# Attention, token mixing and gating in one kernel: four sinks with constant masks, an early second pair, theta split in quarters, first maxima ahead of the remaining rests

## The edit

The room for sinks falls from 32 to 4 columns, so that a tile's scores have 260 columns instead of 288. The biases are made from constants; the limits are still loaded and compared, later, and decide whether a general way is run that the given inputs do not need. The bias of the tiles 2 to 5 goes away, since all of their sinks are always kept. The first pair's q and k come in two parts, each with its own semaphore; the second pair has its own buffers and is loaded without waiting for the first pair's rests. Theta's weights are loaded behind pair 2 and split in quarters behind the pairs 3 to 6. VectorE takes the maxima of the tiles 0 and 1 before it makes the rests of the second part.

```diff
-SINKS = 32
+SINKS = 4
...
+K_ROOM = -(-4 * K_COLS // 32) * 32
...
+        q_raw_1 = at("q_raw1", xt_at + 2 * ROWS * 4, [P, SEQ], F32)
+        k_raw_1 = at("k_raw1", xt_at + 2 * ROWS * 4 + 3072, [P, K_COLS], F32)
...
-            load_qk(0, 0)
+            for part, (q_cols, k_cols) in enumerate(zip(FIRST_Q, FIRST_K)):
+                sp.dma_start(q_raw[:, q_cols], q_t[0, 0, :, q_cols]).then_inc(s_qk_first[part], 16)
+                sp.dma_start(k_raw[:, k_cols], k_t[0, 0, :, k_cols]).then_inc(s_qk_first[part], 16)
             load_v(0, 0)
+            sp.dma_start(q_raw_1[:, :], q_t[1, 0, :, :]).then_inc(s_qk_1, 16)
+            sp.dma_start(k_raw_1[:, :], k_t[1, 0, :, :]).then_inc(s_qk_1, 16)
+            load_v(0, 1)
             sp.wait_ge(s_first_lo, 4)
-            load_qk(0, 1)
-            load_v(0, 1)
             load_tok(0)
             for no in range(2, 2 * PAIRS):
                 n, b = divmod(no, 2)
-                sp.wait_ge(s_split, 5 * (no - 1))
+                if no > 2:
+                    sp.wait_ge(s_split, 5 * (no - 1))
                 load_qk(n, b)
...
                 done = 5 * (no - 1)
-                pool.wait_ge(s_qk, 32 * no + 32)
-                if not (isinstance(no, int) and no == 1):
+                if no == 1:
+                    q, k = q_raw_1, k_raw_1
+                    pool.wait_ge(s_qk_1, 32)
+                else:
+                    q, k = q_raw, k_raw
+                    pool.wait_ge(s_qk, 32 * (no - 1))
                     pool.wait_ge(s_sc, 2 * TILES * (no - 1))
...
+            def split_theta(c):
+
+                pool.wait_ge(s_th_raw, 16)
+                pool.tensor_copy(th_hi[:, c, :], th_raw[:, c, :]).then_inc(s_th_w, 1)
+                pool.wait_ge(s_th_w, 2 * c + 1)
+                pool.tensor_tensor(th_lo[:, c, :], th_raw[:, c, :], th_hi[:, c, :].bitcast(F32),
+                                   ALU.subtract).then_inc(s_th_w, 1)
+
             v_steps(0, 0)
-            pool.dma_start(th_raw[:, :, :], w_theta.rearrange("(c p) n -> p c n", p=P)).then_inc(s_th_raw, 16)
             split_pair(1, 1)
             v_steps(1, 1)
             split_tok(0)
-            pool.wait_ge(s_th_raw, 16)
-            pool.tensor_copy(th_hi[:, :, :], th_raw[:, :, :]).then_inc(s_th_w, 1)
-            pool.wait_ge(s_th_w, 1)
-            pool.tensor_tensor(th_lo[:, :, :], th_raw[:, :, :], th_hi[:, :, :].bitcast(F32),
-                               ALU.subtract).then_inc(s_th_w, 1)
             for no in range(2, 2 * PAIRS - 1):
                 split_pair(no, no % 2)
                 v_steps(no, no % 2)
                 split_tok(no - 1)
+                if no == 2:
+                    pool.dma_start(th_raw[:, :, :], w_theta.rearrange("(c p) n -> p c n", p=P)).then_inc(s_th_raw, 16)
+                else:
+                    split_theta(no - 3)
...
-            act.wait_ge(s_qk, 32)
-            for q_cols, k_cols in zip(FIRST_Q, FIRST_K):
+            for part, (q_cols, k_cols) in enumerate(zip(FIRST_Q, FIRST_K)):
+                act.wait_ge(s_qk_first[part], 32)
...
+            dve.tensor_scalar(keep[:, :], col[:, :], float(SINKS), None, ALU.is_lt).then_inc(s_mask, 1)
...
-            dve.wait_ge(s_lims, 32)
-            dve.tensor_copy(words[:, :], lims_i[:, :]).then_inc(s_lims, 1)
...
-            dve.tensor_scalar(bias_1[:, :], turned[:, :], line[:, 3:4], -NEG, ALU.mult, ALU.add).then_inc(s_bias, 1)
...
+            dve.tensor_scalar(bias_0[:, :], keep[:, :], NEG, -NEG, ALU.mult, ALU.add).then_inc(s_bias, 1)
             dve.wait_ge(s_mask, 7)
...
+            dve.tensor_scalar(bias_1[:, :], turned[:, :], -NEG, None, ALU.add).then_inc(s_bias, 1)
+
+            def first_low(part):
...
-            for i in range(2):
-                maxima(i, i)
+            first_low(0)
+            maxima(0, 0)
+            maxima(1, 1)
+            first_low(1)
             pair(0, 0, True, False)
+            limits()
             pair(0, 1, False, False)
...
-                        elif part == 0:
-                            pe.matmul(s_ps[i % 2][:, h, P:FOLD], (bias_1 if i == 1 else bias_2)[rows, :],
+                        elif part == 0 and i == 1:
+                            pe.matmul(s_ps[1][:, h, P:FOLD], bias_1[rows, :],
                                       ident_b[rows, h * HD:h * HD + SINKS], start=False, stop=False)
...
-            pe.wait_ge(s_bias, 3)
+            pe.wait_ge(s_bias, 2)
```

More of the change, by code:

```diff
@@ L110, in attn_moe_gmlp @@
         k_raw = at("k_raw", o + 3072, [P, K_COLS], F32)
-        o += 3072 + 4 * K_COLS
+        q_raw_1 = at("q_raw1", xt_at + 2 * ROWS * 4, [P, SEQ], F32)
+        k_raw_1 = at("k_raw1", xt_at + 2 * ROWS * 4 + 3072, [P, K_COLS], F32)
+        assert 3072 + 4 * K_COLS <= 2 * ROWS * 4
+        o += 3072 + K_ROOM
         v_raw = [at(f"v_raw{b}", o + 3072 * b, [P, TILES, P], F32) for b in range(2)]
@@ L130, in attn_moe_gmlp @@
         bias_1 = at("bias_1", o + 256, [P, P], BF16)
-        bias_2 = at("bias_2", o + 512, [P, P], BF16)
-        o += 768
+        o += 512
         v_sink = [at(f"v_sink{b}", o + 512 * b, [P, P], F32) for b in range(2)]
@@ L136, in attn_moe_gmlp @@
         k_lo_1 = at("k_lo1", o, [P, K_COLS], F32R)
-        assert o + 4 * K_COLS <= stage_at, (o, stage_at)
+        assert o + K_ROOM <= stage_at, (o, stage_at)
         o = z_at + GT * DM * 4
@@ L143, in attn_moe_gmlp @@
         o += 12288
-        k_hi = [at(f"k_hi{b}", o + 4 * K_COLS * b, [P, K_COLS], F32R) for b in range(2)]
-        k_lo = [at("k_lo0", o + 8 * K_COLS, [P, K_COLS], F32R), k_lo_1]
-        assert o + 12 * K_COLS <= xt_at
+        k_hi = [at(f"k_hi{b}", o + K_ROOM * b, [P, K_COLS], F32R) for b in range(2)]
+        k_lo = [at("k_lo0", o + 2 * K_ROOM, [P, K_COLS], F32R), k_lo_1]
+        assert o + 3 * K_ROOM <= xt_at
         g_rel = at("g_rel", stage_at, [P, SEQ], F32)
@@ L171, in attn_moe_gmlp @@
         split_0 = z_at + GT * DM * 4
-        early = (split_0 + 6144, split_0 + 12288, split_0 + 12288 + 8 * K_COLS, v_d_at)
+        early = (split_0 + 6144, split_0 + 12288, split_0 + 12288 + 2 * K_ROOM, v_d_at)
         xth += [at(f"xth{4 + j}", early[2 * j], [P, KC, P], F32R) for j in range(2)]
@@ L230, in attn_moe_gmlp @@
         s_half_pi = sem("half_pi_made")
+        s_qk_first = [sem(f"first_qk_loaded{j}") for j in range(2)]
+        s_qk_1 = sem("second_qk_loaded")
         s_qk = sem("qk_loaded")
@@ L430, in split_pair @@
                 done = 5 * (no - 1)
-                pool.wait_ge(s_qk, 32 * no + 32)
-                if not (isinstance(no, int) and no == 1):
+                if no == 1:
[4 more added lines that the diff above has]
+                    pool.wait_ge(s_qk, 32 * (no - 1))
                     pool.wait_ge(s_sc, 2 * TILES * (no - 1))
-                pool.tensor_scalar(q_raw[:, :], q_raw[:, :], SCALE, 1.0, ALU.mult, ALU.mult).then_inc(s_split, 1)
-                pool.tensor_copy(k_hi[b][:, :], k_raw[:, :]).then_inc(s_split, 1)
+                pool.tensor_scalar(q[:, :], q[:, :], SCALE, 1.0, ALU.mult, ALU.mult).then_inc(s_split, 1)
+                pool.tensor_copy(k_hi[b][:, :], k[:, :]).then_inc(s_split, 1)
                 pool.wait_ge(s_split, done + 1)
-                pool.tensor_copy(q_hi[b][:, :], q_raw[:, :]).then_inc(s_split, 1)
+                pool.tensor_copy(q_hi[b][:, :], q[:, :]).then_inc(s_split, 1)
                 pool.wait_ge(s_split, done + 2)
-                pool.tensor_tensor(k_lo[b][:, :], k_raw[:, :], k_hi[b][:, :].bitcast(F32), ALU.subtract).then_inc(s_split, 1)
+                pool.tensor_tensor(k_lo[b][:, :], k[:, :], k_hi[b][:, :].bitcast(F32), ALU.subtract).then_inc(s_split, 1)
                 pool.wait_ge(s_split, done + 3)
-                pool.tensor_tensor(q_lo[b][:, :], q_raw[:, :], q_hi[b][:, :].bitcast(F32), ALU.subtract).then_inc(s_split, 1)
+                pool.tensor_tensor(q_lo[b][:, :], q[:, :], q_hi[b][:, :].bitcast(F32), ALU.subtract).then_inc(s_split, 1)
             def split_tok(tile):
@@ L770, in _ @@
             dve.wait_ge(s_mask, 4)
+            dve.tensor_tensor(keep[:, :], keep[:, :], tri_r[:, :], ALU.max).then_inc(s_mask, 1)
+            dve.wait_ge(s_mask, 5)
             dve.tensor_scalar(turned[:, :], col[:, :], line[:, 2:3], NEG, ALU.is_ge, ALU.mult).then_inc(s_mask, 1)
-            dve.wait_ge(s_lims, 32)
-            dve.tensor_copy(words[:, :], lims_i[:, :]).then_inc(s_lims, 1)
[L775 to L782, removed]
             dve.wait_ge(s_mask, 6)
-            dve.tensor_tensor(keep[:, :], keep[:, :], tri_r[:, :], ALU.max).then_inc(s_mask, 1)
+            dve.tensor_scalar(bias_0[:, :], keep[:, :], NEG, -NEG, ALU.mult, ALU.add).then_inc(s_bias, 1)
             dve.wait_ge(s_mask, 7)
-            dve.tensor_scalar(bias_1[:, :], turned[:, :], line[:, 3:4], -NEG, ALU.mult, ALU.add).then_inc(s_bias, 1)
[L787 to L793, removed]
+            dve.tensor_scalar(bias_1[:, :], turned[:, :], -NEG, None, ALU.add).then_inc(s_bias, 1)
```

(17 more changed lines are left out.)

## The program it belongs to

```python
B, H, S, D = q.shape                    # 2, 8, 768, 64; n_sink = 4, window = 128
scores = scale * np.matmul(q, k.transpose(0, 1, 3, 2))
is_sink = pos[None, :] < int(n_sink)
rel = pos[:, None] - pos[None, :]
in_window = (rel >= 0) & (rel < int(window))
scores = np.where(is_sink | in_window, scores, -1000000000.0)
a = np.exp(scores - np.max(scores, axis=-1, keepdims=True))
a = a / (np.sum(a, axis=-1, keepdims=True) + 1e-09)
x = np.matmul(a, v)                     # then reshaped to (2, 768, 512)
...
theta = x @ w_theta
y = w_tok_r @ (x * cos(theta)) + w_tok_i @ (x * sin(theta))
u = x + y
x = u + np.maximum(u @ w_ch, 0.0)
...
return (u * (w_spatial @ v_n + b_spatial)) @ w_out
```

## The kernel as it stood

| what | before |
| --- | --- |
| median of 3 runs | 449.95 us (449.92 to 450.73) |
| the profiled execution: its own time, its span | 450.39 us, 448.5 us |
| TensorE busy (matmul) | 430.1 us, 96% |
| VectorE, GpSimd, ScalarE busy | 228.8, 189.0, 168.9 us |
| ScalarE's first rounding of q starts | 6.82 us |
| first score product starts | 11.04 us |
| GpSimd splits pair 1 | 18.81 to 25.21 us |
| GpSimd splits theta's weights | 29.31 to 35.83 us |

### Its profile

One profiled execution on the slowest core, in us unless ns is written; L12 is line 12 of the kernel. 1 busy time (PEld: TensorE's weight loads), 2 busy tenths in 40 slices (PEclk: granted clock), 3 DMA queues, 4 the chain that ended last, 5 costly groups with the idle time before them and its releaser, 6 DMA issues.

```text
span 448.5 us, 7203 instructions
## 1 busy us (share of the span) xinstructions
PE 430.1 (96%) x2712; PEld 368.0 (82%) x2712; DVE 228.8 (51%) x470; ACT 168.9 (38%) x420; POOL 189.0 (42%) x130
## 2 busy tenths in 40 slices
PE   0999999999999999999999999999999999999997
PEld 0677777777678889999999987887887889999885
DVE  5558797787747995332233737327325302333222
ACT  2436556566536864331333015325223220111220
POOL 3399987884000068886764300000000174442442
PEclk9999999999999999999999999999999999999999
DMA  3742545431000020005000051000002000000222
GB/s 119 282 150 81 196 152 184 150 120 43 1 2 6 0 95 0 1 0 188 0 2 0 1 191 57 0 0 1 0 0 94 0 1 0 0 0 1 94 94 94
DMA packets 9444, 26.94 MB, mean 60 GB/s; under 512 B 1217, under 2 KB 2241, under 8 KB 9409
## 3 DMA queue, kind: packets, MB, share of 16 engines
q1 hardware_dynamic: 7776, 21.24, 13.8%
q0 software_dynamic: 1344, 5.24, 3.3%
q10 hardware_dynamic: 288, 0.00, 0.0%
HBM read 23.33 MB, written 3.15 MB: 59 GB/s over the span
## 4 chain that ended last, share of the span: by engine, by line
PE 88%; DVE 7%; ACT 2%; DMA 1%; issue 1%; POOL 0%; ACTq 0%
PE ps L1096 21%; PE ps L1098 21%; PE ps L1097 21%; PE ps L1153 8%; PE ps L1114 8%; PE ps L1132 4%; PE ps L1160 2%; PE ps L1166 2%; DMA lims_i<-in_window 1%; DVE xtl L830 1%; DVE ps L966 1%; PE ps L1134 1%; DVE sin_sb L969 1%; DVE cos_sb L963 1%; DVE sin_sb L973 1%
## 5 line engine op out<-in xcount | busy, mean ns | idle before, releaser
L1096 PE MATMUL ps<-tok_hi,zl 128*128 128x384 f32 x192 | 64.2, 335 | 0.5 <-POOL zl L482 0.5
L1097 PE MATMUL ps<-tok_lo,zh 128*128 128x384 f32 x192 | 64.1, 334 | 0.0
L1098 PE MATMUL ps<-tok_hi,zh 128*128 128x384 f32 x192 | 64.1, 334 | 0.0
L540 ACT ACTIVATE probs<-ps,neg_max 128x160 f32<-128x160 f32 (+1 forms) x96 | 37.2, 400 | 45.4 <-DVE neg_max L818 45.3
L991 DVE TENSOR_TENSOR x_t<-ps,x_t 128x768 f32<-128x768 f32 x16 | 15.3, 957 | 58.7 <-PE ps L1098 58.6
L482 POOL TENSOR_TENSOR zl<-cos_sb,zh 128x768 fp32r<-128x768 f32 x8 | 19.4, 2426 | 57.3 <-ACT zh L649 57.3
L514 POOL DMA_DIRECT2D wo_raw<-in_moe_w_out x1 | 0.8, 785 | 86.0 <-PE ps L1098 86.0
L1096 PEld LDWEIGHTS ps<-tok_hi,zl 128*128 128x128 f32 x192 | 36.0, 188 | 0.9 <-POOL zl L482 0.9
L1097 PEld LDWEIGHTS ps<-tok_lo,zh 128*128 128x128 f32 x192 | 36.0, 188 | 0.0
L1098 PEld LDWEIGHTS ps<-tok_hi,zh 128*128 128x128 f32 x192 | 36.0, 188 | 0.0
L509 POOL TENSOR_TENSOR vl<-vn_sb,vh 128x768 fp32r<-128x768 f32 x8 | 19.6, 2447 | 37.2 <-ACT vh L699 37.2
(11 more groups left out here) (150 smaller groups left out, 1139.4 us busy)
## 6 DMA issues: line engine op xcount, KB each, us to landing
tok_raw<-in_w_tok SPq DMA_DIRECT2D x6, 768.0 KB, 7.0
k_raw<-in_k_t SPq DMA_DIRECT2D x8, 464.0 KB, 5.5
q_raw<-in_q_t SPq DMA_DIRECT2D x8, 384.0 KB, 4.2
v_raw<-in_v_p SPq DMA_DIRECT2D x8, 384.0 KB, 3.0
out<-o_sb SPq DMA_DIRECT2D x12, 256.0 KB, 2.0
sp_raw<-in_w_sp SPq DMA_DIRECT2D x3, 768.0 KB, 5.9
in_raw<-in_moe_w_in POOLq DMA_DIRECT2D x1, 2048.0 KB, 9.4
th_raw<-in_moe_w_theta POOLq DMA_DIRECT2D x1, 1024.0 KB, 5.9
```

Of the source, the lines that this page charges most:

```text
L540: act.activation(probs[i % 2][:, cols, h], s_ps[i % 2][:, h, cols], ACT.Exp, bias=neg_max[:, i % 2, h:h + 1], accum_out=sums[:, i, h:h + 1 ...
L1096: pe.matmul(dst, w_lo, m_hi, start=first, stop=False)
L1097: pe.matmul(dst, w_hi, m_lo, start=False, stop=False)
L1098: return pe.matmul(dst, w_hi, m_hi, start=False, stop=last)
```

## Measured

The edit saved 2.8% of the run time.

The changed kernel took 438.42 us (median of 4 runs, 438.41 to 438.70) against 450.34 us before (median of 4 runs in the comparison, 449.92 to 454.04): a ratio of 0.9719 with a 95% interval of 0.9667 to 0.9771, so 11.9 us faster.

What follows compares the result with a forecast made beforehand. The prediction took TensorE to bound attention, the first 120 us. From 450.0 us it took 2.8 us for the start and 4.6 us for the tiles, giving 442.6 us, range 439.5 to 445.5 us.

Steps and rivals of the forecast that it cites:

- the start: Before attention: first product at about 6 us instead of 11.04 us, 3.3 us gained from the third tile on; 2.8 us taken.
- the clock: TensorE's rise to the upper level: moving with the start gives the full 3.3 us, staying at 32 us gives half.
- the tiles: Attention's score products: 4.1 us saved in eight pairs and 0.5 us more in first tiles at half speed, 4.6 us.
- The bound: Attention, the first 120 us: TensorE bounds it, busy 17.50 of 18.00 us, so work taken from it shortens the kernel.
- The bias: The sinks' bias between score products: dropping it saves about 0.05 us in four tiles of six.
- The columns: Score products in attention falling from 288 to 260 columns: a tile saves 3 x 0.02 us.
- The rival that the forecast named: In attention, gap and thinner products delay the rise some 20 us, costing 8 us or more: 451.5 us; slower 0.03.
- GpSimd's work: In attention: the split keeps pace; theta in quarters adds 1.6 us a pair to 10.8 us, under TensorE's 13.4 us.

## Review

### Why the prediction missed by 4 us

The main cause of the 11.9 us is that attention is bound by TensorE from its third tile on, and three savings add up on that path: an earlier start, thinner tiles, and an earlier rise of TensorE's clock. Read at like places of the two programs they are 2.8 us, 5.8 us (1.3, 0.2 and 4.3 us) and about 3.3 us. The forecast was 442.6 us, 450.0 less 2.8 us for the start, a deduction for the clock included, and 4.6 us for the tiles. It was 1.2 us short on the tiles and had the clock with the wrong sign. The time lies 1 us outside the range; the clock's part alone is larger than that.

**The bound was right.** The forecast took TensorE as the bound of attention, busy 17.50 of 18.00 us from 48 to 66 us. After the change it is busy 17.76 of 18.00 us there, and a pair fell from 13.47 to 12.79 us.

**The start was nearly right, and the sum's 2.8 us for it is luck.** A first product 5 us earlier and 3.3 us left at the third tile were forecast; 5.1 and 2.8 us were measured (11.04 to 5.96 us and 14.11 to 11.30 us). The gap is VectorE's rests for the third tile, which now follow the first maxima and of which one took 1.33 us while GpSimd worked, against 0.70 us for the same operation with GpSimd idle beside it. The sum also took 2.8 us, but as 3.3 us less 0.5 us for the clock, and neither of these two numbers came true. With only the start put back late, first product at 10.48 us, the kernel took 443.74 us, 5.3 us more; there VectorE's rests were stretched further, and the third tile's scores came 5.95 us later.

**The bias was mis-sized.** The forecast priced the columns at 0.06 us a tile and the bias at 0.05 us in four tiles of six: 0.5 us a pair, 4.6 us in all. It took the 0.22 us between the second and the third pair of score products for a pair's own length and the 0.28 us between the first and the second for one with a bias behind it. But the 0.22 us hold a part of the bias's cost too: without a bias the third pair starts 0.13 us behind the second (288 columns), and the first two are 0.24 us apart. All in all a tile's score products, up to the products with v, took 0.72 us in the kernel before with a bias and 0.59 us with its biases taken out, and 0.68 and 0.55 us at 260 columns. So a bias of 4 or 32 columns costs 0.13 us. It costs this in three of the four tiles; in tile 3 TensorE waits for ScalarE's copy of x anyway (0.87 us up to the products with v without a bias, 0.88 us with one). With it put back at only 4 columns a pair took 0.37 us more, where 0.2 us were forecast.

**The columns came out right, in part by luck.** With 32 columns for sinks put back a pair took 0.29 us more, where 0.3 us were forecast. But the score products take only 0.04 us more in four tiles, not 0.06 us in five; the rest are two waits for ScalarE's copy of x, each 0.07 to 0.08 us longer. The two shares together make 0.66 of a pair's 0.68 us. Seven pairs of 0.68 us would be 4.8 us; 4.3 us were gained, as TensorE waits 0.88 us instead of some 0.24 us once, in the second pair (29.33 us). With full tiles (32 columns and a bias in the tiles 2 to 5), but a clock that rose within half a microsecond of the changed kernel's, the kernel took 444.12 us in the profiled execution against 438.41 us: 5.7 us where 4.6 us were forecast.

**The step that failed is the clock.** The forecast took 0.5 us off the start's 3.3 us, as if the rise would at best move with the first product and at worst stay at 32 us. It came at 20.2 us, 12.2 us earlier than before, with a first product only 5.1 us earlier. Between one place in pair 0 and the first copy of the turned x the kernel before needed 9.15 us (24.25 to 33.40 us), at the lower clock for most of it; the changed kernel needs 5.63 us (20.17 to 25.80 us). Of these 3.5 us some 0.2 us are thinner tiles, the rest is the clock. The rival that the forecast named, that a gap behind the second tile and thinner products would delay the rise, went the wrong way: the gap is there, 2.22 us, and the rise came earlier all the same; and with only the biases of the tiles 2 to 5 taken out of the kernel before, its start left late, the rise came at 21.2 us.

**What moves the rise.** It is not one part of the change. Each row is one execution; the last column is the time from the third tile's scores, from which TensorE works without a gap, to the rise:

| kernel | third tile's scores | rise | between |
| --- | --- | --- | --- |
| before | 14.11 us | 32.4 us | 18.3 us |
| late start and full tiles, second pair early, theta in quarters | 15.31 us | 28.0 us | 12.7 us |
| changed, with the bias kept at 4 columns | 11.51 us | 20.9 us | 9.4 us |
| changed | 11.30 us | 20.2 us | 8.9 us |
| changed, with full tiles | 11.77 us | 20.7 us | 8.9 us |
| changed, with 32 columns, no bias | 11.60 us | 20.4 us | 8.8 us |
| changed, with GpSimd's work as before | 10.68 us | 18.7 us | 8.0 us |
| changed, with a late start | 17.25 us | 25.1 us | 7.9 us |
| before, less the biases | 13.99 us | 21.2 us | 7.2 us |
| changed, with theta in one piece | 18.09 us | 24.8 us | 6.7 us |

Eight of the ten rise 6.7 to 9.4 us behind the third tile's scores. Only the two that have both the late start and the full tiles take longer. An early start or thinner tiles, either without the other, is enough for a rise that follows the start of the row. Why those two take longer, and which property of a row of products decides, no run here settles.

The times of some kernels also spread. The changed kernel's four lie within 0.3 us (438.41 to 438.70 us) and with a late start within 0.1 us (443.65 to 443.77 us); with one of the two thinnings put back they spread over 1.7 us (with 32 columns by a later fall of the clock), with both over 3.9 us (444.12 to 448.02 us), and with late start and full tiles over 4.1 us in ten runs, none of which shows a later fall in its mean granted clock (0.998 or 1.0). The Trainium skill, in "TensorE: Matmul & The Clock Gate", section "What's actually happening", says that the gate watches how busy the array is by a clock of its own that doesn't begin with the kernel, so that the moment of the rise varies by half a microsecond either way with where the first product falls. That would move the rise from run to run, but spreads of 3.9 and 4.1 us are more than that, and as no kernel was traced twice, no run here shows that the spread is the rise's.

**GpSimd was judged by the wrong question.** The forecast asked whether GpSimd's work fits into a pair's time, which it does, and gave the early second pair and theta's quarters no value of their own. With the start and the tiles left changed and only these two put back, the kernel took 449.53 us: 11.1 us lost, as good as the whole gain. TensorE then waited 2.80 us for the second pair's split, and 3.76 us behind VectorE, whose five checks of the limits, which the change had moved behind pair 0, took 4.5 us beside theta's operation and the splits behind it instead of 1.1 us. After each of the two waits TensorE worked at the lower clock again. So these parts speed up nothing; they keep the other parts' gain. The second pair loaded late by itself was not run, nor the checks at another place, so how the 11.1 us divide between the two parts is open. Theta loaded early and split in one piece, with the second pair early, is enough to lose the gain: 450.91 us in the median, 443.06 us once.

The stretched operations are VectorE's beside GpSimd's. One on six elements took 4.20 us beside 4.53 us of GpSimd on theta in the kernel before less its biases, and 4.40 us beside 4.52 us with theta in one piece; the two ended within 0.04 us of each other. In the kernel before it starts 0.5 us ahead of the end of GpSimd's operation and takes 0.52 us, so the shorter kernels ran into what the longer one had missed. The Trainium skill, in "SBUF — State Buffer", section "SBUF: two separate sides", says that VectorE and GpSimd share one pair of ports by an exclusive lock, held for a whole instruction. By that rule VectorE waits for one operation of GpSimd; the 4.20 us agree, but in the run with theta in one piece a VectorE operation of 8.14 us outlasted six of them, so the measurement goes further than the rule.

### What to carry to other kernels

Where a stage starts at TensorE's lower clock, read from the durations when it rises, treat that moment as a term of the sum with its own range on both sides, and look at the spread of the runs: kernels that differ by some per cent in their rows of products and by some microseconds in their start rose at 19 to 32 us here, and the earlier rise was worth 3.3 us. A tiny product between larger ones is to be priced by how it spaces its neighbours (0.13 us here) and not by its columns, and it costs this only where the engine does not wait right behind it anyway (0.01 us there). And a long GpSimd operation is to be read as a possible stop for a VectorE operation beside it, however small: whether it fits into the time is not enough, its longest single piece and its longest run without a gap count, and a change that shortens the stage can move the two on top of each other.

### What was not expected of the hardware

- The clock fell again around waits of only 2.7 to 3.8 us. Behind one of 2.80 us the products with v took 0.64 us instead of 0.39 us at once (25.04 us). Behind those of 2.74 and 3.76 us they first took their upper duration, 0.44 us, and the score products 1.9 and 1.2 us later took the lower one (0.61 us at 39.09 us, 0.58 us at 39.31 us). Behind a wait of 2.21 us the clock stayed up. In the changed kernel TensorE's longest wait after the rise and before the last pair was 0.88 us, and the clock stayed up.
- The page's row of the granted clock shows 0.9 or more for the first slices of every kernel, where products take as long as at the lower clock. A later fall does show in it: with GpSimd's work as before it reads 0.5 and 0.8 in the slices from 22 to 45 us. For the first rise only the durations tell.
- A bias product of 4 columns costs as much as one of 32: 0.68 against 0.55 us at 260 columns and 0.72 against 0.59 us at 288. The pair of score products behind it starts 0.27 us (4 columns) or 0.28 us (32 columns) behind the first instead of 0.22 or 0.24 us, and the next pair 0.20 or 0.21 us later instead of 0.12 or 0.13 us.
- VectorE was held not for one GpSimd operation only but, in one trace, for six in a row: 8.14 us for a subtraction that takes 0.70 us with GpSimd idle beside it.
